# Attention and two mixtures of experts on one core: earlier gate tiles and earlier scores, ranks and places in the last expert

### What is the reference?

```python
def reference(...):
    x = attention(x, state)              # rows (2304, 512), reordered
    x = _moe_ref(x, w_gate, w1, w2)      # first mixture: every expert on every row
    return _moe2_ref(x, ...)             # second mixture: one expert a row

def _moe_ref(x, w_gate, w1, w2):         # N 2304, D 512, E 8, F 1024
    P = np.exp(x @ w_gate - max)         # then 8 rounds of row and column scaling
    for e in range(E):
        h = np.maximum(x @ w1[e], 0.0)
        out += P[:, e:e + 1] * (h @ w2[e])
    return out

def _moe2_ref(x, w_gate, w_output_gate, w1, w2):
    logits = x @ w_gate
    e_idx = np.argmax(logits, axis=1)    # each row's expert
    gate_w = softmax(logits)[row, e_idx]
    eom = 1.0 / (1.0 + np.exp(-(x @ w_output_gate)))
    for e in range(E):
        mask = e_idx == e
        h = np.maximum(x[mask] @ w1[e], 0.0)
        out[mask] = gate_w[mask, None] * eom[mask, e, None] * (h @ w2[e])
    return out
```

### Which lines change?

In the last expert the gate tiles of batch 1 move from steps 243 to 246 to steps 240 to 243, and the tile of state rows moves from step 240 to 239. DVE's `scores` and `counts_ahead` of the first part move from step 248 to 244, its `places` from 251 to 247, its `lanes` from 252 to 249; PE's `ranks` of the first part move from step 250 to 245, and PE's wait for the first part's counts at step 249 goes. Gate tiles of batches 0 and 2, and the second and third parts, stay where they are.

```diff
-        GATE_AT = {STEPS - XS + (b + 1) * CF + (3 if b + 2 < B else 0) + j: b * J + j for b in range(B - 1) for j in range(J)}
-        GATE_AT[STEPS - XS + 2 * CF] = NT - 1
+        GATE_AT = {STEPS - XS + (b + 1) * CF + (0 if b else 3) + j: b * J + j for b in range(B - 1) for j in range(J)}
+        GATE_AT[STEPS - XS + 2 * CF - 1] = NT - 1
...
                 if i in GATE_AT:
                     gate_tile(GATE_AT[i])
-                if i == LAST + 1:
-                    pe.wait_ge(onehot_ready, 1)
                 if i - 1 in GATE_AT:
                     gate_logits(GATE_AT[i - 1])
-                if i == LAST + 2:
+                if i == LAST - 3:
                     pe.wait_ge(pool_made, MADE_ALL)
                     ranks(0)
...
-                if i == LAST:
+                if i == LAST - 4:
                     dve.wait_ge(pool_made, MADE_ALL)
                     link(V.tensor_scalar(ahead[:, 0, :], first_score[:, :], 0.0, None, ALU.mult))
                     scores(0)
                     counts_ahead(0)
-                if i == LAST + 3:
+                if i == LAST - 1:
                     places(0)
-                if i == LAST + 4:
+                if i == LAST + 1:
                     lanes(0)
                 if i == LAST + 5:
                     scores(1)
                     counts_ahead(1)
                 if i == STEPS - 2:
                     places(1)
                 if i % CF == CF - 1:
                     add_block(i)
```

### What does the profiler show before the change?

One profiled execution on the slowest core, in us unless ns is written; L12 is line 12 of the kernel. 1 busy time (PEld: TensorE's weight loads), 2 busy tenths in 40 slices (PEclk: granted clock), 3 DMA queues, 4 the chain that ended last, 5 costly groups with the idle time before them and its releaser, 6 DMA issues.

```text
span 1556.8 us, 20392 instructions
## 1 busy us (share of the span) xinstructions
PE 1526.9 (98%) x7249; PEld 1244.7 (80%) x7250; DVE 670.6 (43%) x1111; ACT 489.2 (31%) x822; POOL 57.2 (4%) x80
## 2 busy tenths in 40 slices
PE   6999999999999999999999999999999998999998
PEld 4778868888888888888888888888888887888886
DVE  6555654345434533343344334433432248356221
ACT  5533352223222422232233223322322223345211
POOL 2000000000000000000000000000000001111111
PEclk9999999999999999999999999999999998999999
DMA  8600253223322341333123222321210205464110
GB/s 263 179 20 21 74 183 109 68 68 95 95 68 68 113 122 44 94 112 96 62 77 122 68 68 77 114 68 61 89 34 29 80 28 192 157 213 149 35 40 25
DMA packets 97109, 143.33 MB, mean 92 GB/s; under 512 B 16512, under 2 KB 50304, under 8 KB 97024
## 3 DMA queue, kind: packets, MB, share of 16 engines
q1 hardware_dynamic: 92480, 129.08, 26.0%
q0 software_dynamic: 4000, 12.59, 2.6%
q10 hardware_dynamic: 544, 0.52, 0.1%
HBM read 98.62 MB, written 42.99 MB: 91 GB/s over the span
## 4 chain that ended last, share of the span: by engine, by line
PE 94%; DVE 2%; DMA 1%; issue 1%; ACT 1%; SPq 0%; ACTq 0%; DVEq 0%; POOL 0%; POOLq 0%
PE PS L909 15%; PE PS L911 15%; PE PS L910 15%; PE PS L892 7%; PE PS L894 7%; PE PS L893 7%; PE PS L679 3%; PE PS L1116 2%; PE PS L1118 2%; PE PS L1117 2%; PE PS L1137 2%; PE PS L1135 2%; PE PS L1136 2%; PE PS L1126 1%; PE PS L668 1%; PE PS L925 1%
## 5 line engine op out<-in xcount | busy, mean ns | idle before, releaser
L1622 DVE SCALAR_TENSOR_TENSOR hTl<-PS,hTh 128x512 fp32r<-128x512 f32 x256 | 176.8, 691 | 580.3 <-ACT hTh L1286 580.1
L909 PE MATMUL PS<-w2h,hTh 128*128 128x512 f32 x1024 | 405.1, 396 | 0.0
L911 PE MATMUL PS<-w2h,hTl 128*128 128x512 f32 x1024 | 399.0, 390 | 0.0
L910 PE MATMUL PS<-w2l,hTh 128*128 128x512 f32 x1024 | 398.9, 390 | 0.0
L1286 ACT ACTIVATE hTh<-PS 128x512 fp32r<-128x512 f32 x256 | 153.1, 598 | 686.8 <-PE PS L894 686.8
L909 PEld LDWEIGHTS PS<-w2h,hTh 128*128 128x128 f32 x1024 | 192.3, 188 | 50.0 <-issue 10.5
L911 PEld LDWEIGHTS PS<-w2h,hTl 128*128 128x128 f32 x1024 | 192.2, 188 | 40.9
L910 PEld LDWEIGHTS PS<-w2l,hTh 128*128 128x128 f32 x1024 | 192.4, 188 | 38.1
L892 PE MATMUL PS<-aTh,swh 128*128 128x512 f32 x512 | 201.8, 394 | 3.8 <-DVE swl L1618 2.4
L894 PE MATMUL PS<-aTh,swl 128*128 128x512 f32 x512 | 199.9, 390 | 0.0
L893 PE MATMUL PS<-aTl,swh 128*128 128x512 f32 x512 | 199.8, 390 | 0.0
(11 more groups left out here) (258 smaller groups left out, 1556.8 us busy)
## 6 DMA issues: line engine op xcount, KB each, us to landing
sw_rows<-swout SPq DMA_DIRECT2D x124, 256.0 KB, 3.4
swraw<-sw_rows SPq DMA_DIRECT2D x496, 64.0 KB, 2.2
raw<-in_moe_w SPq DMA_DIRECT2D x10, 2048.0 KB, 8.5
w1raw<-in_moe_w SPq DMA_DIRECT2D x67, 256.0 KB, 4.1
w2raw<-in_moe_w SPq DMA_DIRECT2D x64, 256.0 KB, 3.4
x_rows<-acc SPq DMA_DIRECT2D x16, 256.0 KB, 2.7
x_in<-in_x POOLq DMA_DIRECT2D x12, 256.0 KB, 5.1
w1raw_more<-in_moe_w SPq DMA_DIRECT2D x5, 256.0 KB, 6.8
```

The lines of the kernel that those rows point to most:

```text
L909: mm(PS[:, 4 + j, :], hTh[:, i % 2, ts], w2h[:, fc, :], start=(fc == 0), stop=False)
L910: mm(PS[:, 4 + j, :], hTh[:, i % 2, ts], w2l[:, fc, :], start=False, stop=False)
L911: last = mm(PS[:, 4 + j, :], hTl[:, i % 2, ts], w2h[:, fc, :], start=False, stop=(fc == CF - 1))
L1622: V.scalar_tensor_tensor(out=hTl[:, i % 2, :], in0=PS[:, 0, :], scalar=0.0, in1=hTh[:, i % 2, :].bitcast(F32), op0=ALU.max, op1=ALU.subtra ...
```

### How long did it take before?

| | before |
|---|---|
| time, median of 3 (lowest to highest) | 1558.02 us (1557.65 to 1558.6) |
| time of the profiled execution | 1558.58 us |
| its span | 1556.8 us |
| PE busy | 1526.9 us (98%) |
| DVE busy | 670.6 us (43%) |
| ACT busy | 489.2 us (31%) |
| chain that ended last | PE 94%, DVE 2%, ACT, DMA and issue 1% each |
| mean granted TensorE clock | 0.992 |

### What was expected?

The prediction took PE to bound the steps that the change touches, so only DVE's order at step 247 could move the time: 1558.0 us plus a pause of 1.7 us makes 1559.7 us, range 1558.2 to 1561.5.

### What happened to the run time?

The edit hardly moved the run time (+0.18%).

The changed kernel took 1561.62 us (median of 10, 1559.14 to 1564.69) against 1558.02 us (median of 10, 1556.99 to 1560.28). The ratio is 1.0018, 95% interval 1.0010 to 1.0026, which is 2.8 us of 1558 us (1.6 to 4.1). It is slower by 0.18%, just within 0.2%, and the interval reaches past that. A second comparison on one chip gave 1.0022 (1.0013 to 1.0032).

What follows compares the result with a forecast made beforehand.

Steps and rivals of the forecast that it cites:

- PE bounds these steps: Steps the change touches: PE is busy throughout, so moving its transposes, logits and ranks removes no work; no gain.
- The last part of the routing: Behind the loop: it keeps its place and its length, so no change in time.
- The pause at step 247: Placing ahead of the additions: first addition ends at H + 7.3, hidden matmuls at H + 5.6; PE stands about 1.7 us.
- Step 245 as tight but free: Scores, counts and the split behind them end about 4.0 us into a step of 4.2 us; nothing added.
- The clock: TensorE's clock after pauses at steps 247 and 245: a drop was only the strongest way to slower, outside the 1559.7 us.
- the bad case: Pauses at steps 247 and 245 lower TensorE's clock for a stretch, losing about 4.4 us: 1564 us; chance of slower 0.12.
- The sum: Whole kernel: 1558.0 + 1.7 = 1559.7 us, 0.1% more; chance 0.84 for within 0.2%.

### Why was the prediction right on the pause and short on its price?

**The cause.** The kernel became slower by 2.8 us (ratio 1.0018, 1.0010 to 1.0026; 1561.62 against 1558.02 us) because the placing of the first nine tiles' rows, 3.75 us of DVE, was put ahead of the four additions that close a batch, and PE must have the first of these additions before it can write the next batch's output banks. This happens in step 247, and PE stood still for 1.88 us in each of four traces. With the placing one step earlier, at step 246, and all the rest of the change kept, the ratio was 0.9997 (0.9988 to 1.0006) and PE did not wait. With nothing of the change but a pause of 1.89 us forced on the kernel before, it was 1.0015 (1.0006 to 1.0025). The forecast was 1.7 us more, which lies in the measured interval of 1.6 to 4.1 us, near its lower end.

**PE bounds these steps, so moving its work wins nothing: right.** PE was busy throughout them before, and the change with the placing at step 246 took as long as before, 91.08 against 91.16 us for the last 18 steps of the loop. The last part of the routing kept its place, behind the loop.

**The pause at step 247, forecast as 1.7 us from the distances of rows: right, a little low.** The forecast put the placing's 3.75 us and the first addition's 0.68 us behind the point at which DVE had reached the additions before, and set the sum against the end of PE's hidden matmuls, 5.6 us into the step. The wait was 1.88 us and cost PE 2.04 us between two starts of matmuls that are 0.23 us apart otherwise. The hidden matmuls ended where forecast, 5.6 us into the step (1248.14 to 1253.74). What the forecast left out is the time from the end of the first addition, at about 1255.4 us, to PE's next matmul at 1255.62: about 0.2 us.

**Step 245 as tight but free: right.** The forecast had the choice of expert and the counts, 3.1 us, with a split behind them end 4.0 us into a step of 4.2 us, and added nothing. The chain took 3.10 us once PE had the logits, the split behind it was done in time, and no trace of the change has a wait of PE there.

**The clock: the term that was mis-sized.** The half clock was in the forecast only as the way to 1564 us, a loss of 4.4 us if this pause and a second one at step 245 brought it, and the likeliest time, 1559.7 us, had nothing for it. In one of four traces of the changed kernel the granted clock fell from 1.00 to 0.50 about a microsecond after the 1.88 us pause, for 3.4 us, and the last steps of the loop took 94.78 us, not 93.2: 1.6 us. That execution took 1564.69 us. Its last steps hold 3.6 of its 6 us over the profiled execution of before; the rest lies outside them. The mechanism named for the bad case was thus real, with one pause and no second one, and with a smaller loss than the 4.4 us given: one drop costs 1.6 us here, and 1.7 us in the two traces of the kernel before in which a forced pause of 1.89 or 4.20 us brought it. The Trainium skill, "TensorE: Matmul & The Clock Gate", Part 1, tells of a gate with a half-rate and a full-rate state, and says of the slow matmuls at a kernel's start that their count varies from run to run of one kernel because the activity window is free-running. The four traces of one code, one with the drop and three without, would agree with that if it holds in the middle of a kernel too, which no run here shows.

**The sum.** 1558.0 plus 2.0 us of pause makes 1560.0, and a drop of 1.6 us in one execution of four adds 0.4: 1560.4. The ratio puts the kernel at 1560.8 us, the median is 1561.62, a tenth above the upper end of the range of 1558.2 to 1561.5. The difference to 1560.8 is far inside the interval. The mean clocks of all executions say roughly how much of the whole is clock. The mean span of the changed kernel was 1559.9 us in 23 executions, that of the kernel before 1557.0 us in 77: 2.9 us more. Multiplying each span by what its mean granted clock, known to 0.001, lacked to 1 gives 13.6 us lost to the clock against 12.9, so by this estimate 0.7 us of the 2.9 is clock (standard error 0.4) and 2.2 us is not, close to the pause's 2.0. Where in the kernel the 0.7 us fall is not shown. The drop behind the pause is one place. Another is the stretch behind the loop, where the half clock lasted 20.5 us in two of the four traces of the change, 13.7 and 13.6 in the other two, and 13.7 in the one trace of before; from the last split of a hidden chunk to the first matmul of the second mixture's experts they took 29.46 and 29.19 us against 27.51, 27.38 and 27.93. But these times do not go with the pause: the half clock there lasted 17.1 us with the placing at step 246 and no pause, and 13.6 us with a pause of 4.20 us forced on the kernel before. Single executions settle none of this: they differ by up to 2.7 us in the part of the span that the change does not touch.

### What carries over to other kernels?

Work that an idle-looking engine gets for nothing is free only between two of its deadlines: lay down, from the start of the step, when each operation in the queue is wanted, and keep fillers out of the step where another engine waits for a short operation at its end. Here one step earlier is free and the chosen step costs PE 2 us, and now and then the clock besides, with the same 3.75 us of work. Moving off-path work earlier won nothing here, where PE was busy throughout. Price a pause of PE at its length plus the half clock that may follow.

### What was not expected of the hardware?

The drop of TensorE's clock behind a pause did not come in every execution of the same code. Behind pauses of 0.58 to 1.64 us there was none in four traces, behind 1.88 and 1.89 us it came in two of five, and behind 4.20 us in the one trace taken. When it came, the clock was 0.50 for about 3.4 us and began 0.75 to 1.4 us after PE had resumed, while PE was fully busy again:

```profile
1256.00:1257.00 1.00, 0.39 (x2) 0.38 (x3) 1.00 (x2) 0.00 (x0) 0.00 (x0) 1.00 0.00 0
1257.00:1258.00 1.00, 1.00 (x5) 0.81 (x4) 1.00 (x3) 0.00 (x0) 0.00 (x0) 0.68 0.69 256
1258.00:1259.00 1.00, 1.00 (x4) 0.80 (x3) 1.00 (x3) 0.00 (x0) 0.00 (x0) 0.50 1.04 363
```

These are windows of the kernel before with the pause of 4.20 us: PE resumes at 1256.61, and the clock is halved from about 1257.4. Who looks for the loss in the pause alone misses it.
